# A three-product model kernel: the opening of its recurrence reordered, inverses shared out otherwise, the third stage written out

## What was changed

In the common order, the preparation of stage 2 moves ahead of the first chunk. GpSimd now inverts stages 0 and 2 and all later ones, VectorE stage 1; stages 1 and 2 have lanes of their own (LN1, LN2). TensorE's steps of the recurrence rotate over seven banks up to `narrow`, and over four from there on; before, over four throughout. `warm` multiplies the constant identity by itself in bank 7, 34 products in all. Stage 2 is a function of its own, `third_stage`, with the first fill behind the output of its first chunk; before, the first fill stood ahead of that output, behind `scores(4, 0)`. All inversion parts of stage 3 stand in it. GpSimd's subtraction of each expert unit is cut into eight, and `first_unit` and `split_xs` have other places among the last fills.

```diff
--- before.py
+++ after.py
...
         XB_tail = [sb(sbm, f"XB_tail{i}", [128, BT], F32R) for i in range(2)]
-        first = ExitStack()
-        LN0 = sb(first, "LN0", [128, HALF, HALF])
-        LU0 = sb(first, "LU0", [128, HALF // 2, HALF])
-        LT0 = sb(first, "LT0", [128, HALF, HALF // 2])
-        PROD0 = sb(first, "PROD0", [128, 128])
-        first.close()
+        second = ExitStack()
+        LN1 = sb(second, "LN1", [128, HALF, HALF])
+        LU1 = sb(second, "LU1", [128, HALF // 2, HALF])
+        LT1 = sb(second, "LT1", [128, HALF, HALF // 2])
+        PROD1 = sb(second, "PROD1", [128, 128])
+        LN2 = sb(second, "LN2", [128, HALF, HALF])
+        second.close()
...
             def begin():
 
+
                 for x in range(2):
                     load_decays(0, x)
                     load_keys(0, x)
-                for x in range(2):
-                    load_decays(1, x)
+                for j in range(1, 3):
+                    for x in range(2):
+                        load_decays(j, x)
                 scan(0, 0)
                 reciprocal(0, 0, 0)
                 reciprocal(0, 0, 1)
...
                 scan(1, 0)
                 reciprocal(1, 0, 0)
                 scores(0, 1)
+                load_keys(1, 1)
                 save_blocks(0)
                 lanes(0)
-                load_keys(1, 1)
                 load_last(0)
+                own(0)
+                all_parts(0)
                 reciprocal(1, 0, 1)
                 scale(1, 0)
                 turn_kb(1, 0)
                 scan(1, 1)
                 reciprocal(1, 1, 0)
                 scores(1, 0)
+                load_keys(2, 0)
                 reciprocal(1, 1, 1)
                 scale(1, 1)
                 turn_kb(1, 1)
+                scan(2, 0)
+                reciprocal(2, 0, 0)
                 scores(1, 1)
+                load_keys(2, 1)
                 save_blocks(1)
                 lanes(1)
-                for x in range(2):
-                    load_decays(2, x)
-                    load_keys(2, x)
-                own(0)
-                all_parts(0)
-                own(1)
-                all_parts(1)
-                save(0)
-                bring(0)
+                load_last(1)
                 for g in range(2):
                     load_raw(g)
-                scan(2, 0)
-                reciprocal(2, 0, 0)
                 reciprocal(2, 0, 1)
                 scale(2, 0)
-                corner_first(0)
                 turn_kb(2, 0)
-                corner_last(0)
                 scan(2, 1)
                 reciprocal(2, 1, 0)
                 scores(2, 0)
+                reciprocal(2, 1, 1)
+                scale(2, 1)
+                turn_kb(2, 1)
+                own(1)
+                invert(1, 0)
+                scores(2, 1)
+                save_blocks(2)
+                lanes(2)
+                for part in range(1, len(CHUNKS_INV)):
+                    invert(1, part)
+                for x in range(2):
+                    load_keys(3, x)
+                save(0)
+                bring(0)
+                own(2)
+                all_parts(2)
+                warm(14)
+                corner_first(0)
+                warm(4)
+                corner_last(0)
                 right_sides(0, 0)
-                reciprocal(2, 1, 1)
-                load_last(1)
+                warm(4)
                 solve(0, 0)
-                scale(2, 1)
+                warm(4)
                 update(0, 0)
-                turn_kb(2, 1)
                 attend(0, 0)
                 save(1)
-                scores(2, 1)
+                warm(4)
+                output(0, 0)
                 bring(1)
-                output(0, 0)
-                save_blocks(2)
                 store_y(0, 0)
+                save(2)
+                right_sides(0, 1)
                 split_up(0)
                 split_down(0)
-                right_sides(0, 1)
                 corner_first(1)
-                lanes(2)
                 solve(0, 1)
                 corner_last(1)
-                own(2)
-                all_parts(2)
                 update(0, 1)
                 right_sides(1, 0)
+                bring(2)
                 attend(0, 1)
                 solve(1, 0)
                 output(0, 1)
                 store_y(0, 1)
+                load_last(2)
                 for x in range(2):
                     load_decays(3, x)
-                    load_keys(3, x)
                 update(1, 0)
-                load_last(2)
                 attend(1, 0)
                 split_up(1)
                 split_down(1)
                 output(1, 0)
                 store_y(1, 0)
+                right_sides(1, 1)
+                corner_first(2)
+                solve(1, 1)
+                corner_last(2)
                 scan(3, 0)
                 reciprocal(3, 0, 0)
-                right_sides(1, 1)
+                update(1, 1)
                 reciprocal(3, 0, 1)
                 scale(3, 0)
-                solve(1, 1)
-                save(2)
+                attend(1, 1)
+                turn_kb(3, 0)
                 scan(3, 1)
-                update(1, 1)
-                turn_kb(3, 0)
                 reciprocal(3, 1, 0)
-                attend(1, 1)
-                bring(2)
+                output(1, 1)
+                store_y(1, 1)
+                load_x(0)
+                for x in range(2):
+                    load_decays(4, x)
                 scores(3, 0)
                 reciprocal(3, 1, 1)
-                output(1, 1)
-                store_y(1, 1)
+                narrow()
+
+            def third_stage():
+
+                right_sides(2, 0)
                 scale(3, 1)
-                corner_first(2)
+                solve(2, 0)
                 turn_kb(3, 1)
-                load_x(0)
-                corner_last(2)
+                update(2, 0)
                 scores(3, 1)
                 save_blocks(3)
                 for x in range(2):
-                    load_decays(4, x)
                     load_keys(4, x)
                 lanes(3)
                 own(3)
+                all_parts(3)
+                attend(2, 0)
+                load_last(3)
+                split_x(0)
+                output(2, 0)
+                store_y(2, 0)
+                scan(4, 0)
+                reciprocal(4, 0, 0)
+                fill()
+                right_sides(2, 1)
+                reciprocal(4, 0, 1)
+                scale(4, 0)
+                fill()
+                turn_kb(4, 0)
+                scan(4, 1)
+                fill()
+                solve(2, 1)
+                reciprocal(4, 1, 0)
+                fill()
+                update(2, 1)
+                reciprocal(4, 1, 1)
+                save(3)
+                fill()
+                scores(4, 0)
+                scale(4, 1)
+                bring(3)
+                fill()
+                attend(2, 1)
+                fill()
+                turn_kb(4, 1)
+                fill()
+                output(2, 1)
+                store_y(2, 1)
+                for x in range(2):
+                    load_decays(5, x)
+                scores(4, 1)
+                save_blocks(4)
+                for x in range(2):
+                    load_keys(5, x)
+                fill()
+                corner_first(3)
+                lanes(4)
+                fill()
+                corner_last(3)
+                own(4)
                 for part in range(2):
-                    invert(3, part)
+                    invert(4, part)
 
...
-                step = 0
-
-                def between():
-                    nonlocal step
-                    if j > 2 or step >= LAG:
-                        fill()
-                    step += 1
...
             begin()
-            for j in range(2, NJ):
+            third_stage()
+            for j in range(3, NJ):
                 stage(j)
             end_a()
             unit_first()
-            left = N_PIECES - made
-            for n in range(left):
+            first = made
+            while made < N_PIECES:
+                n = made - first
                 if n == 1:
                     split_x(NS - 1)
-                if n == 14:
-                    first_unit()
                 if n % 8 == 0 and n < 32:
                     load_xs(n // 8)
-                if n % 8 == 4 and 8 < n < 32:
-                    split_xs(n // 8 - 1)
-                fill()
+                if made % 4 == 2 and 12 <= n < 16:
+                    first_unit()
+                if made % 8 == 2 and 8 < n < 40:
+                    split_xs((n - 9) // 8)
+                fill()
+
+        def by_pool(j):
+
+            return j if j == 0 else j - 1
+
+        def lanes_of(j):
+
+            return LN1 if j == 1 else LN2 if j == 2 else LN
 
...
                 if n == 0 and blk:
                     pe.wait_ge(x2_ready, 3 * blk)
+                elif n == 0:
 ```

(131 more changed lines are left out.)

3 lines of the change are left out of this document (1 added, 2 removed).

## What the kernel has to compute

```python
state = zeros(B, H, D, D)                       # B, H, S, D = 4, 8, 768, 40
for t in range(S):
    y[:, :, t] = einsum('bhd,bhde->bhe', rt, state)
    Sa = einsum('bhde,bhe->bhd', state, at)
    state = state * wt[:, :, None, :] - einsum('bhd,bhe->bhde', Sa, bt) + einsum('bhd,bhe->bhde', vt, kt)
x = y.transpose(0, 2, 1, 3).reshape(B * S, H * D)        # 3072 x 320
x = (maximum(x @ w_in, 0) ** 2) @ w_out                  # d_ff 2048
p = probs / probs.sum(-1, keepdims=True)                 # 4 experts
out = sum(p[:, e:e+1] * (maximum(x @ w1[e], 0) @ w2[e]) for e in range(4))   # 1024 wide each
```

## The kernel as it stood

| | |
|---|---|
| Time, median of 3 runs | 1529.98 us |
| The profiled execution's own time | 1532.89 us |
| Its span | 1531.1 us |
| TensorE (PE) busy | 1388.8 us, 91% |
| VectorE (DVE) busy | 782.5 us, 51% |
| ScalarE (ACT) busy | 486.1 us, 32% |
| GpSimd (POOL) busy | 397.7 us, 26% |
| Mean granted clock of TensorE | 0.967 |
| Chain that ended last | PE 72%, DVE 11%, issue 5%, DMA 4%, POOL 4%, ACT 3% |

### Its profile

The page is one execution under the profiler, slowest core; times in us unless marked ns, Lnnn a source line. Parts: engine busy times, 40 slices in busy tenths (PEclk is TensorE's granted clock), DMA queues, the critical chain, the costliest instruction groups (busy, mean ns, idle before and its releaser), DMA issues.

```text
span 1531.1 us, 37390 instructions
## 1 busy us (share of the span) xinstructions
PE 1388.8 (91%) x16320; PEld 1195.3 (78%) x16320; DVE 782.5 (51%) x1137; ACT 486.1 (32%) x861; POOL 397.7 (26%) x731
## 2 busy tenths in 40 slices
PE   3187879899898989999979999999999999999999
PEld 2176757777777877778767899899899998899898
DVE  7836637767767677554565543333333333333333
ACT  1032334444544544455554312121121212121111
POOL 0525447548448356440010101010010101010000
PEclk9996689999999989999999999999999999999999
DMA  5545554764754846542533301001010101000011
GB/s 145 120 107 123 140 135 103 177 159 113 194 139 119 198 115 149 140 123 68 159 116 120 126 6 38 1 1 38 1 39 0 39 1 38 1 1 1 1 48 56
DMA packets 143718, 130.06 MB, mean 85 GB/s; under 512 B 98628, under 2 KB 113988, under 8 KB 142532
## 3 DMA queue, kind: packets, MB, share of 16 engines
q1 hardware_dynamic: 111364, 92.93, 23.2%
q10 hardware_dynamic: 32192, 34.74, 8.6%
HBM read 107.19 MB, written 20.45 MB: 83 GB/s over the span
## 4 chain that ended last, share of the span: by engine, by line
PE 72%; DVE 11%; issue 5%; DMA 4%; POOL 4%; ACT 3%; SPq 2%; ACTq 0%; DVEq 0%; POOLq 0%
PE bank L739 31%; PE bank L747 21%; PE bank L779 6%; DVE CI L845 2%; POOL LU L1287 2%; PE bank L783 2%; POOL PROD L1285 2%; PE bank L573 1%; PE bank L711 1%; PE bank L560 1%; DMA LN<-blocks_scratch 1%; PE bank L716 1%; DVE KBT L856 1%; PE bank L676 1%; ACT GH L1182 1%
## 5 line engine op out<-in xcount | busy, mean ns | idle before, releaser
L747 PE MATMUL bank<-UC,HH 128*128 128x320 f32 x1536 | 345.6, 309 | 1.4 <-DVE X L1029 1.4
L1241 ACT ACTIVATE HH<-bank 128x512 fp32r<-128x512 f32 x192 | 114.1, 598 | 523.6 <-PE bank L739 523.6
L739 PE MATMUL bank<-XC_hi,UC 128*128 128x512 f32 x768 | 270.4, 392 | 1.2 <-DVE HL L1054 1.2
L1054 DVE SCALAR_TENSOR_TENSOR HL<-bank,HH 128x512 fp32r<-128x512 f32 x192 | 132.0, 691 | 254.6 <-ACT HH L1241 254.4
L747 PEld LDWEIGHTS bank<-UC,HH 128*128 128x128 f32 x1536 | 258.6, 188 | 3.8 <-DVE X L1029 1.8
L747 PE MATMUL bank<-UC,HL 128*128 128x320 f32 x768 | 237.0, 309 | 0.0
L1303 POOL TENSOR_TENSOR UC<-RAWC,UC 128x2816 fp32r<-128x2816 f32 x8 | 50.1, 6258 | 657.8 <-ACT UC L1209 657.8
L1033 DVE SCALAR_TENSOR_TENSOR X<-bank,P,X 128x320 f32<-128x320 f32 x168 | 92.5, 551 | 171.5 <-PE bank L747 171.5
L739 PEld LDWEIGHTS bank<-XC_hi,UC 128*128 128x128 f32 x768 | 144.1, 188 | 32.5 <-DVE HL L1054 1.5
L739 PE MATMUL bank<-XB_hi,U1B 128*128 128x512 f32 x384 | 148.8, 428 | 22.7 <-DVE XB_lo L937 15.3
L1287 POOL TENSOR_TENSOR LU<-LU,PROD 128x30 f32<-128x30 f32 (+4 forms) x330 | 161.1, 488 | 25.8
(11 more groups left out here) (112 smaller groups left out, 2571.4 us busy)
## 6 DMA issues: line engine op xcount, KB each, us to landing
U1R<-in_wb ACTq DMA_DIRECT2D x46, 384.0 KB, 3.3
U2R<-in_wb ACTq DMA_DIRECT2D x46, 320.0 KB, 3.8
RAWC<-in_wc SPq DMA_DIRECT2D x8, 1408.0 KB, 6.2
KBT<-in_kb SPq DMA_DIRECT2D x24, 416.0 KB
RV<-in_rv SPq DMA_DIRECT2D x12, 832.0 KB
VU<-in_vn SPq DMA_DIRECT2D x12, 640.0 KB
LN<-blocks_scratch SPq DMA_DIRECT2D x24, 256.0 KB, 4.0
CT<-in_w SPq DMA_DIRECT2D x24, 211.2 KB
```

What stands on the lines that cost most here:

```text
L739: t = pe.matmul(bank[i][:, :], lhs, rhs, start=n == 0, stop=n == len(pairs) - 1)
L747: t = pe.matmul(bank[i][:, 0:DM], g[:, f, cols], wt, start=f == 0 and n == 0, stop=f == n_f - 1 and n == 2)
L1054: dve.scalar_tensor_tensor(out=HL[step % 2][:, f, :], in0=bank[i][:, :], scalar=0.0, in1=HH[step % 2][:, f, :].bitcast(F32), op0=ALU.max, ...
L1241: act.activation(HH[step % 2][:, f, :], bank[i][:, :], ACT.Relu).then_inc(hh_c, 1)
```

## Forecast, written ahead of the run

The prediction took TensorE to bound almost the whole kernel, so the gain had to come from the opening: 24 (earlier first fill) + 8 (clock) - 5 (collisions) = 27 us, giving 1503 us, range 1488 to 1517 us.

## Timing with the edit

Slower: a run takes 0.78% more time than it did.

The kernel after takes 1542.61 us, the median of 6 runs (1539.17 to 1545.76), against 1530.03 us before in the same comparison: a ratio of 1.0078, 95% interval 1.0054 to 1.0103. It is slower by some 12 us. The profiled execution has a span of 1544.0 us, 12.9 more than before.

A forecast was written before the change was run, and what follows sets the result against it.

The forecast's parts named there:

- TensorE bounds the kernel, and the fills keep it busy once they run: Almost the whole kernel: TensorE busy 1388.8 of 1531.1 us, so the change is worth what it takes from the opening.
- The wait of 31.7 us should nearly go once GpSimd starts stage 2's inverse near 75 us: Opening: with the third stage scored early into its own buffer, TensorE's 31.7 us wait for an inverted block nearly goes.
- So the first fill comes 24 us earlier: End of the opening: the first fill leaves its bank near 153 instead of 177 us, 24 us on the path.
- The price of 8 us: Opening: VectorE, with the third stage's scaling and second inverse, delays the first corner and update by an estimated 8 us.
- The constant products hold the clock: 8 us back: Opening: constant products and earlier fills hold the clock for part of the stretch, regaining 8 of an estimated 24 us.
- Fills among short dependent steps cost 5 us, a guess: Fills among short dependent steps collide with VectorE's evictions: a guess of minus 5 us.
- The opening as the source of the loss, the rival: The experiments' theory B: loss from the opening's clock, constant products or slower chunks, or slow fills; no chance given.
- The moved splits near 780 us change little: Near 780 us: the moved splits and GpSimd's subtraction in eight parts change little; no size given.
- The strongest way to the other side, 1535 us: Opening: late third-stage block transfers, chunks waiting some 30 us, falling clock, added products: 1535 us; slower by over 0.2%: 0.04.

The follow-up runs named there:

- both reliefs of the opening: Stage 3's decays loaded ahead of stage 2's bulk loads and the constant products left out, against the kernel with stage 4's scores and lanes ahead: 1532.62 us, ratio 1.0000.

## Review

### Why the prediction was wrong: what waits behind stage 3's inverse, not when stage 2's is ready

**The main cause.** The change writes out the third stage with the scoring of stage 4's second half behind the return of stage 3's inverse, and with the fetch of its blocks into lanes further behind that return than before. ScalarE takes part in the return, and does nothing else until the inverse is there: from 194 to 217 us. TensorE's scoring waits 15.3 us for a ScalarE eviction, GpSimd gets stage 4's blocks 28.9 us after it has ended stage 3 (before 19.2), and stage 4's inverse is ready at 278.2 us instead of 260.4. The fills behind it keep this lag, 17 to 20 us up to the 81st up part. With the scores alone put ahead of the return again, the kernel took 1535.36 us (ratio 1.0041, interval 1.0019 to 1.0064); with the fetch into lanes also put right behind the return, 1530.51 us (0.9979, interval 0.9956 to 1.0003), against 1542.61 us (1.0078, interval 1.0054 to 1.0103) for the change. Those two moves undo the loss of time, with the rest of the change left in; in the trace some 6 us of lag are still there at the 81st up part and are made up among the last fills. With 10 rows of stage 3's inversion left out, the kernel took 1531.63 us (1.0013, interval 0.9996 to 1.0030), which shows the same chain from its other end.

**TensorE bounds the kernel, and the fills keep it busy once they run.** This fits the trace from about 320 us on (busy 391 of the 420 us up to 740, before 397). It was wrong for the stretch of 180 to 290 us: the fills had started at 177 us, and TensorE still stood idle for 15.3 and 9.1 us in two waits. Neither was at a fill. Both were at steps of the recurrence that ScalarE, itself waiting for an inverse, held up, and the fills behind these steps in the order could not start either.

**The wait of 31.7 us should nearly go once GpSimd starts stage 2's inverse near 75 us.** This is the step that failed first: it laid the wait at the wrong inverse. TensorE's wait of 31.7 us ended at 71.83 us, at the first corner product, and was for stage 0's inverse; the wait for stage 2's, ended at 147.69 us, was 4.8 us. GpSimd did start stage 2's inverse at 73.98 us and turned it at 101.9 us instead of 139.2, and the 4.8 us went altogether. Of the 31.7 us, 16.4 are left (10.0 and 6.4): TensorE now prepares stage 2 in that time. But that did not bring stage 0's inverse any sooner. Its corner was evicted at 79.98 us, where it had been at 73.78.

**So the first fill comes 24 us earlier.** It had no 24 us to take, since 31.7 - 8 started from the wrong wait. What stage 2's early inverse was worth can be read behind the last output of stage 1. From the output of chunk (1, 1) to the right sides of chunk (2, 0) it took 16.6 us before (141.88 to 158.44) and 4.1 us after (154.38 to 158.43): 12.5 us gained, less than the 24. And that output came 12.5 us later than before. The two cancel, the right sides stand at 158.4 us in both kernels, and the first fill was evicted at 177.6 instead of 177.2 us; it stands behind the output of chunk (2, 0) now, which came 6.1 us earlier (173.58 instead of 179.67).

**The price of 8 us.** It was looked for at the first corner, and there it was 6.2 us (79.98 against 73.78), most of it made up by the output of chunk (0, 0), 0.8 us late. It arose later, between chunks (0, 0) and (1, 1), 12.5 us in all. Two contributions show in the trace: the clock in 110 to 120 us (0.50 with TensorE busy all ten, where it was 1.00 and 7.6 us busy), and the scan of stage 3, which waited 5.5 us for decays loaded behind bulk loads; of that, 2.5 us reach TensorE as a wait for scaled keys. What each is worth on the path, and how the rest divides, was not settled.

**The constant products hold the clock: 8 us back.** The products moved the clock, but nothing came of it in the time. With them the upper level came at 70.1 us, during their first group, and was lost at 76.9 us, inside a wait of TensorE of 6.4 us; without them it came at 100.4 us. For 80 to 120 us the mean granted clock is then 0.67 with the products (14 + 4 * 4 = 30 in all, not 34) and an estimated 0.62 without; in the kernel before it was an estimated 0.76. (The column of the view says 0.87 and 1.00 for the latter two, since it prints 1.00 ahead of the first record of the clock. The products' durations there, 311 ns where the upper level gives 216, are those of the lower level.) A clock short of 1.00 over 40 us is a mixture of the two levels, 1.2 and 2.4 GHz. Without the products the kernel took 1539.91 us (1.0068, interval 1.0044 to 1.0093), against 1.0078 (1.0054 to 1.0103) with them: no difference that these runs resolve, and no sign of 8 us. Nor did the change lose clock over the opening as a whole: for 80 to 240 us the mean comes to 0.74 in both kernels, the one before with the lower level up to its first record. The Trainium skill (TensorE: Matmul & The Clock Gate, The HAM clock gate) says that the gate follows how busy the array has been recently; the trace agrees that idleness goes with the lower level (0.50 in the kernel after in 210 to 220 us, where TensorE was busy 0.5 us of ten).

**Fills among short dependent steps cost 5 us, a guess.** This was not measured by itself, and the trace shows little of it. From 180 to 320 us TensorE waited for VectorE 9.1 us once, which came from ScalarE's gap, and otherwise 3.2 and 0.3 us.

**The opening as the source of the loss, the rival.** With stage 3's decays loaded first the kernel took 1539.31 us (1.0070), no clear gain. With both reliefs of the opening on top of the two moves it took 1532.62 us (1.0000), no better than without them. What is won there did not reach the end of the kernel; in the traces it waits at stage 3's inverse.

**The moved splits near 780 us change little.** Probably mis-sized. The moved splits and GpSimd's subtraction in eight parts were put at little. Between the 81st up part and the end, the kernel after gains back 7.5 us (lag 20.4, then 12.9), and TensorE's idle time in 740 to 900 us falls from 16.4 to 11.0 us. This is read from two traces, and neither move was run by itself; the kernel with both moves shows the same (6.0 us behind at the 81st up part, 1.6 ahead at the end).

**The strongest way to the other side, 1535 us.** This was the slow outcome that the prediction named: the four chunks still wait some 30 us behind stage 2's late blocks, and the clock falls. It had the right sign, by another cause. In the kernel after, stage 2's blocks were in time; the waits that cost stood one and two stages further on.

### What to carry to other kernels

When a step is moved ahead, follow the next two links of the same chain in the new order: here stage 2 gained 37 us on GpSimd, and stages 3 and 4 lost 7.5 and 17.8. An instruction that waits in the order of an engine which also empties banks holds up everything behind it, so what the next long latency needs (here the scores and their save) belongs ahead of that wait, and the fetch that must follow it belongs right behind. Before a long wait is counted as a gain, look up in the timeline at which time it ends and for which stage: here 31.7 us stood at stage 0 and only 4.8 at the stage that was moved. A wait is worth only its distance to the next thing its consumer needs; in a recurrence look for the state first.

### What the runs showed of the hardware that had not been expected

ScalarE's part of the return is four DMA issues (2.61 us together), and while the first waits, ScalarE evicts nothing: its gap of 23.37 us ended at 217.42 us, right behind the four issues that began at 214.71. The Trainium skill (PSUM — Partial Sum Buffer, Engine vs sequencer instructions) says of ScalarE, VectorE and GpSimd that their "queues are strict FIFO"; the trace agrees, by that gap.

In all the traces TensorE's matmuls run at the lower level from the start to the first record of the clock: at 98.9 us in the kernel before, at 69.7 to 71.3 us in the five kernels with the constant products, at 100.4 and 100.2 us in the two without them. In that stretch the clock column of the profile says 1.00, and only the durations of the matmuls tell the level: a turn of keys took 381 ns there in all eight traces, and 252 or 253 ns at the upper level.

Single executions of one kernel differ by as much as the change costs: the kernel with the scores ahead gave 1528.21 to 1539.97 us in seven runs, and the profiled one took 1532.70 us, near the fast end. Two single traces can't rank kernels that differ by this much.
